# Attention, mixture of experts and gated MLP on one core: outputs spread over VectorE's round, token sums' low parts on GpSimd, column totals on TensorE, the last projection by halves

### What does this kernel compute?

```python
# attention: causal window of 128 positions, plus the first 4 positions for all
scores = scale * (q @ k.T)
scores = where(is_sink | in_window, scores, -1e9)
a = exp(scores - max(scores)); a = a / (sum(a) + 1e-9)
x = (a @ v)                         # heads side by side: N=1536, D=512

# router and experts
logits = x @ w_gate                 # N x 8
P = exp(logits - logits.max())
for _ in range(8):
    P /= P.sum(1, keepdims=True) + 1e-9
    P /= P.sum(0, keepdims=True) + 1e-9     # the column totals
    P *= N / E
for e in range(E):
    out += P[:, e:e+1] * (maximum(out_of_attention @ w1[e], 0) @ w2[e])

# gated MLP
y = ((x @ w_a) * (x @ w_b)) @ w_out
```

### Which lines change?

In attention VectorE's output operations are spread one by one behind the four copies. The low parts of the token sums go to GpSimd, which makes those of a pair two pairs later. The column totals become a product with a matrix of ones on TensorE, issued inside the projections, and the row and column scaling is spread one step per projection over two groups with at most five steps in the first. The scaling of `acc` by the first gate stands in two pieces further ahead in step 1. In the last group the first halves of three projections stand ahead of the last P4 product, and the other halves follow in the order 3, 4, 5, 0, 1, 2. New semaphores and the tile `ones` (128x128 float32) go with it; their declarations are left out here.

```diff
         L_BANK = ((4, 5), (6, 7))
         LT_BANK = 7
+        TOTAL_BANK = 1
+        LAST_BANK = (6, 7, 0, 1, 2, 4)
         Y_BANK = 6
...
 
 
-            for t in range(TILES):
-                sp.wait_ge(s["out_acc"], HTILES * (KT - B) + t + 1)
+            for x in range(TILES):
+                t = x if x < HTILES else HTILES + ORDER[x - HTILES]
+                sp.wait_ge(s["out_acc"], HTILES * (KT - B) + x + 1)
                 sp.dma_start(out_rows[:, t, :], acc[:, t, :]).then_inc(s["out_sent"], 16)
...
             nc.gpsimd.memset(vz[:], 0.0).then_inc(s["sink_zero"], 1)
             nc.gpsimd.memset(ident[:], 0.0).then_inc(s["ident_zero"], 1)
+            nc.gpsimd.memset(ones[:], 1.0).then_inc(s["ones_ready"], 1)
             pool.wait_ge(s["ident_zero"], 1)
...
                 nc.gpsimd.tensor_tensor(s4, a12, s2, ALU.subtract).then_inc(s["s_sum"], 1)
 
-            def column_total(it):
-                pool.wait_ge(s["csum_part"], it + 1)
-                nc.gpsimd.partition_all_reduce(ctot[:], csum[:], P, RADD).then_inc(s["csum_all"], 1)
+            def token_parts_lo(p):
+
+                i, b = divmod(p, B)
+                k = i % 2
+                if i < 2:
+                    pool.wait_ge(s["t_hi"], p + 1)
+                    nc.gpsimd.tensor_tensor(xol[:, 4, k, b, :], x32[:, 5, k, b, :],
+                                            xoh[:, 4, k, b, :].bitcast(F32), ALU.subtract).then_inc(s["t_lo"], 1)
+                else:
+                    pool.wait_ge(s["t_hi"], 4 + 2 * (p - 4) + 1)
+                    nc.gpsimd.tensor_tensor(xol[:, 5:7, k, b, :], x32[:, 5:7, k, b, :],
+                                            xoh[:, 5:7, k, b, :].bitcast(F32), ALU.subtract)
+                    pool.wait_ge(s["t_hi"], 4 + 2 * (p - 4) + 2)
+                    ins = nc.gpsimd.tensor_tensor(xol[:, 2, k, b, :], x32[:, 2, k, b, :],
+                                                  xoh[:, 2, k, b, :].bitcast(F32), ALU.subtract)
+                    if i == KC - 1:
+                        ins.then_inc(s["x_ready"], 1)
...
                         sink_columns(p + 2)
                     normalise(p, own[2:])
+                    if p >= 2:
+                        token_parts_lo(p - 2)
                 pool.wait_ge(s["qk_lo"], 2 * PAIRS)
+                weight_sums(0, 0)
+                token_parts_lo(PAIRS - 2)
...
                                allow_small_or_imprecise_dtypes=True).then_inc(s["d_pos"], 1)
                 pool.wait_ge(s["d_lo"], 2 * GROUPS + 2)
-
-            weight_sums(0, 0)
+                weight_sums(0, 0)
+
             weight_sums(0, 1)
+            token_parts_lo(PAIRS - 1)
             weight_sums(1, 0)
             pool.wait_ge(s["lmax_part"], 1)
             nc.gpsimd.partition_all_reduce(gmax[:, 1:2], gmax[:, 0:1], P, RMAX).then_inc(s["lmax_all"], 1)
-            for it in range(ITERS):
-                column_total(it)
             weight_sums(1, 1)
...
                 mm.then_inc(s["logits"], 1)
 
+            def column_total(it):
+                pe.wait_ge(s["csum_part"], it + 1)
+                if it == 0:
+                    pe.wait_ge(s["ones_ready"], 1)
+                nc.tensor.matmul(ps[:, TOTAL_BANK, 0:E], ones[:], csum[:], start=True, stop=True)\
+                    .then_inc(s["csum_all"], 1)
+
             def turn_sums(v):
...
                 product(name, sub, pi).then_inc(s["prod"], 1)
 
-            def project(n, pi, k, subs):
+            def project(n, pi, k, subs, total=None):
...
                     elif k == 3 and sub == 0:
                         pe.wait_ge(s["h_lo"], H_CREDIT + 8 * g + 8)
+                    if sub == 1 and total is not None:
+                        column_total(total)
                     for m in (2 * sub, 2 * sub + 1):
...
             def group(n, pi, opening=False, closing=False):
                 for name in ("P1", "P5", "P2", "P6", "P3", "P7"):
+                    if name == "P2" and isinstance(n, int):
+                        if n == 0 and pi == 1:
+                            pe.wait_ge(s["csum_part"], 5)
+                        elif n == 1 and pi == 0:
+                            pe.wait_ge(s["gate_now"], 1)
                     unit_product(name, n, 0, pi)
...
                     turn_sums(0)
                     turn_sums(1)
-                project(n, pi, 0, (1,))
+                project(n, pi, 0, (1,), total_in(n, pi, 0))
                 if closing:
...
                         turn_sums(2 * k)
                         turn_sums(2 * k + 1)
-                    project(n, pi, k, (0, 1))
+                    project(n, pi, k, (0, 1), total_in(n, pi, k))
+
+            def total_in(n, pi, k):
+
+                if isinstance(n, int) and n == 0:
+                    if pi == 0 and k >= 2:
+                        return k - 2
+                    if pi == 1 and k == 0:
+                        return 4
+                    if pi == 1 and 2 <= k <= 4:
+                        return k + 3
+                return None
...
                 mm.then_inc(s["z_ps"], 1)
 
+            def project_last(m, tiles):
+
+                k = KT - 1
+                t = STEPS2 - 1
+                for tt in tiles:
+                    half, at = divmod(tt, 3)
+                    toks = slice(at * P, (at + 1) * P)
+                    if at == 0:
+                        pe.wait_ge(s["g_lo"], 4 * k + ((1, 2), (4, 3))[m][half])
+                    if m == 0 and tt == 0:
+                        pe.wait_ge(s["out_acc"], HTILES * k)
+                        pe.wait_ge(s["kept_a"], 4 * KT)
+                    if m == 0 and tt == 5:
+                        pe.wait_ge(s["add_b"], 3 * k + 1)
+                    mm = three_pass(ps[:, LAST_BANK[tt], :], hh[:, m, half, toks], hl[:, m, half, toks],
+                                    w2h[:, 2 * (t % 2) + m, :], w2l[:, 2 * (t % 2) + m, :], m == 0, m == 1)
+                    if m == 1:
+                        mm.then_inc(s["z_ps"], 1)
+
             FULL = ("P1", "P5", "P2", "P6", "P3", "P7")
...
                 if k + 1 < KT:
                     gated_product("P1", 0, k + 1)
-                gated_product("P4", 1, k)
-                if k + 1 < KT:
+                    gated_product("P4", 1, k)
                     for name in FULL[1:]:
                         gated_product(name, 0, k + 1)
-                project2(k, 0)
-                if k + 1 < KT:
+                    project2(k, 0)
                     gated_product("P4", 0, k + 1)
-                for tt in range(1, HTILES):
-                    project2(k, tt)
+                    for tt in range(1, HTILES):
+                        project2(k, tt)
+            project_last(0, (0, 1, 2))
+            gated_product("P4", 1, KT - 1)
+            project_last(0, (3, 4, 5))
+            project_last(1, (3, 4, 5))
+            project_last(1, (0, 1, 2))
...
                 last_hi(n, 1, pi)
                 if opening:
-                    token_parts_hi(PAIRS - 1)
                     gate_exp()
...
                             ws_hi(n + 1, sub, (j,))
 
+            token_parts_hi(PAIRS - 1)
             ws_hi(0, 1, (0, 1, 2))
...
                 nc.vector.tensor_copy(pt[:, 1, i, 0:w], ps[:, T_BANK + 1, 0:w]).then_inc(s["turn_dve"], 1)
 
-            def outputs(p):
+            def output_step(p, x):
 
                 i, b = divmod(p, B)
                 k = i % 2
                 early, late = ps[:, O_BANK, 0:HT], ps[:, O_BANK + 1, 0:HT]
                 t1, t2, t3, t4 = (x32[:, o, k, b, :] for o in (5, 5, 2, 6))
-                dve.wait_ge(s["out_hi"], 2 * p + 1)
-                nc.vector.tensor_tensor(xol[:, i // 2, k, b, :], early, xoh[:, i // 2, k, b, :].bitcast(F32),
-                                        ALU.subtract)
-                dve.wait_ge(s["out_hi"], 2 * p + 2)
-                if i < 2:
+                if x == 0:
+                    dve.wait_ge(s["out_hi"], 2 * p + 1)
+                    nc.vector.tensor_tensor(xol[:, i // 2, k, b, :], early, xoh[:, i // 2, k, b, :].bitcast(F32),
+                                            ALU.subtract)
+                elif x == 1 and i < 2:
+                    dve.wait_ge(s["out_hi"], 2 * p + 2)
                     nc.vector.tensor_tensor(t1, x32[:, 2, k, b, :], early, ALU.subtract).then_inc(s["out_lo"], 1)
-                    return
-                nc.vector.tensor_tensor(t2, late, t1, ALU.subtract).then_inc(s["t_sum"], 1)
-                nc.vector.tensor_tensor(xol[:, 3, k, b, :], late, xoh[:, 3, k, b, :].bitcast(F32), ALU.subtract)
-                nc.vector.tensor_tensor(t3, late, t3, ALU.subtract)
-                dve.wait_ge(s["t_sum"], p - 3)
-                nc.vector.tensor_tensor(t4, early, t2, ALU.subtract).then_inc(s["out_lo"], 1)
-
-            def token_parts_lo(p):
-
-                i, b = divmod(p, B)
-                k = i % 2
-                if i < 2:
-                    dve.wait_ge(s["t_hi"], p + 1)
```

(82 more changed lines are left out.)

### What does the profiler show before the change?

How to read it: one execution, slowest core, us unless ns; L and a number is a source line. 1 busy time by engine, 2 the same in 40 slices (tenths; PEclk the granted TensorE clock), 3 DMA queues, 4 the chain that set the end, 5 groups by cost and what they waited for, 6 DMA issues and landing times.

```text
span 1469.1 us, 20683 instructions
## 1 busy us (share of the span) xinstructions
PE 1407.6 (96%) x7384; PEld 1255.3 (85%) x7384; DVE 802.6 (55%) x1597; ACT 500.4 (34%) x1085; POOL 208.6 (14%) x284
## 2 busy tenths in 40 slices
PE   5886988999999999999999999999999999999998
PEld 4665877889988899988899988899888989999997
DVE  7886654545454444545445454444545566656664
ACT  5764222223232232322223232232322343332331
POOL 3322101101010110101101011010101321111100
PEclk9987998999999999999999999999999999999999
DMA  4221101010010100001000010100001001011002
GB/s 151 85 63 38 43 15 43 16 43 30 29 34 28 52 29 29 29 29 57 27 30 29 29 57 15 43 29 29 29 29 44 15 30 44 17 42 44 29 1 86
DMA packets 49725, 56.47 MB, mean 38 GB/s; under 512 B 2432, under 2 KB 37376, under 8 KB 49664
## 3 DMA queue, kind: packets, MB, share of 16 engines
q1 hardware_dynamic: 44768, 53.26, 11.3%
q10 hardware_dynamic: 4896, 2.41, 0.6%
HBM read 52.51 MB, written 3.15 MB: 38 GB/s over the span
## 4 chain that ended last, share of the span: by engine, by line
PE 89%; DVE 5%; ACT 3%; issue 2%; POOL 0%; DMA 0%; DVEq 0%; POOLq 0%; ACTq 0%
PE ps L601 29%; PE ps L603 29%; PE ps L602 29%; ACT pr L897 2%; PE ps L545 1%; DVE pr L1227 1%; PE ps L626 1%; PE ps L664 1%; DVE pt L1236 0%; ACT pt L906 0%; PE ps L519 0%; DVE pr L1201 0%; DVE acc L1513 0%; DVE w2l L1190 0%; DVE wsl L1190 0%
## 5 line engine op out<-in xcount | busy, mean ns | idle before, releaser
L601 PE MATMUL ps<-xoh,wsh 128*128 128x384 f32 x1232 | 414.4, 336 | 2.8 <-DVE xol L1519 2.1
L603 PE MATMUL ps<-xol,wsh 128*128 128x384 f32 x1232 | 413.2, 335 | 0.0
L602 PE MATMUL ps<-xoh,wsl 128*128 128x384 f32 x1232 | 413.0, 335 | 0.0
L601 PE MATMUL ps<-w2h,hh 128*128 128x512 f32 x912 | 361.7, 397 | 15.1 <-DVE acc L1500 10.1
L603 PE MATMUL ps<-w2l,hh 128*128 128x512 f32 x912 | 360.6, 395 | 0.0
L602 PE MATMUL ps<-w2h,hl 128*128 128x512 f32 x912 | 360.6, 395 | 0.0
L1503 DVE SCALAR_TENSOR_TENSOR acc<-ps,g_now,acc 128x512 f32<-128x512 f32 x180 | 134.9, 750 | 200.4 <-PE ps L603 200.4
L601 PEld LDWEIGHTS ps<-xoh,wsh 128*128 128x128 f32 x1232 | 231.9, 188 | 7.4 <-issue 2.3
L602 PEld LDWEIGHTS ps<-xoh,wsl 128*128 128x128 f32 x1232 | 231.8, 188 | 3.7
L603 PEld LDWEIGHTS ps<-xol,wsh 128*128 128x128 f32 x1232 | 231.8, 188 | 0.0
L601 PEld LDWEIGHTS ps<-w2h,hh 128*128 128x128 f32 x912 | 172.4, 189 | 54.2 <-DVE acc L1500 11.8
(11 more groups left out here) (140 smaller groups left out, 1334.9 us busy)
## 6 DMA issues: line engine op xcount, KB each, us to landing
raw<-in_w_dram SPq DMA_DIRECT2D x32, 512.0 KB, 3.5
raw<-in_w_dram SPq DMA_DIRECT2D x16, 1024.0 KB, 5.1
rk<-in_k_dram SPq DMA_DIRECT2D x8, 384.0 KB, 4.5
rq<-in_q_dram SPq DMA_DIRECT2D x8, 384.0 KB, 5.4
raw<-in_w_a_dram SPq DMA_DIRECT2D x6, 512.0 KB, 3.5
raw<-in_w_b_dram SPq DMA_DIRECT2D x6, 512.0 KB, 3.8
raw<-in_w_out_dram SPq DMA_DIRECT2D x6, 512.0 KB, 3.5
out_dram<-acc SPq DMA_DIRECT2D x12, 256.0 KB, 2.0
```

The lines of the kernel that those rows point to most:

```text
L601: nc.tensor.matmul(o, ah, bh, start=first, stop=False, skip_group_check=True)
L602: nc.tensor.matmul(o, al, bh, start=False, stop=False, skip_group_check=True)
L603: return nc.tensor.matmul(o, ah, bl, start=False, stop=last, skip_group_check=True)
```

### How fast was the old version?

| | |
|---|---|
| median of 3 runs | 1472.44 us (1471.27 to 1473.92) |
| profiled execution | 1470.91 us, span 1469.1 us |
| TensorE busy | 1407.6 us, 96% |
| VectorE, ScalarE, GpSimd busy | 802.6, 500.4, 208.6 us |
| 20 to 140 us: TensorE, VectorE, GpSimd busy | 95.2, 98.9, 39.4 of 120 us |
| 200 to 220 us: TensorE busy | 15.7 of 20 us, granted clock 1.00 |
| 220 to 240 us: TensorE busy | 14.8 of 20 us, granted clock 0.74 |
| GpSimd subtract or add, 128x256 float32 | 737 ns |
| TensorE transpose of 128x128 float32 | 333 ns |
| VectorE add of 128x512 in the last projection | 690 ns |

### Did it help?

The edit saved 1.3% of the run time.

The changed kernel takes 1453.97 us (median of 4 runs, 1452.21 to 1455.97), the kernel before 1472.72 us beside it: the ratio is 0.9873, with a 95% interval of 0.9856 to 0.9891. It is faster by 18.7 us, where 22 were forecast. A second measurement of it gave 1453.3 us and a ratio of 0.9877 (0.9862 to 0.9892).

The account below looks back on a forecast made before the run. The kernel was taken as bound almost everywhere by TensorE, busy 1407.6 of 1469.1 us. Savings of 10 + 3 + 8 + 2 = 23 us off 1472.4 gave 1449; the forecast was 1450 us, range 1441 to 1460.

Parts of the forecast that it names:

- the router: Column totals moved from GpSimd to TensorE end about 12 us of waits and slow passes, less 2 for products: net -10 us.
- Attention: Copies ahead of output steps and eight low parts (8.2 us) off VectorE save about half of TensorE's 13.7 us waits: -8.
- the totals' way to GpSimd and back: Router: each of eight column totals goes through GpSimd and back; TensorE stands 10.1 us behind VectorE's copy into acc.
- The price of the eight products: Router: eight small products with a weight load on TensorE cost about 0.25 us each, 2 us in all.
- The clock term: Router: TensorE's passes at 225 to 230 us run at 0.43 instead of 0.23 us, some 2.4 us more for twelve.
- Gating of acc ahead of the adds: Gating acc in two pieces ahead of the last adds removes most of 3.1 us of waits: -3 us.
- The end: Projections cover waits of 1.9 us for the last low part and 0.7 before; output transfers may be held up: -2.
- The rival of the prediction: GpSimd's late low parts delay first logits and normalised scores, TensorE waits for column sums, clock drops: 1479 us; slower: chance 0.03.

### Why was the prediction right, and which of its terms were not?

The forecast was 1450 us; 1454.0 was measured. The direction and the size hold, and all four terms of the sum have the right sign. The largest source of the gain of 18.7 us is the router: 10.0 us are lost when the column totals alone go back to GpSimd, and 7.6 us is its share by the marks of the two traces. Attention follows with 5.9 us when it is undone, 6.4 us by the marks.

**The router (forecast -10): about right in size, its mechanism only half.** With the eight column totals put back on GpSimd, and nothing else, the changed kernel takes 1464.0 instead of 1454.0 us. The forecast named the totals' way to GpSimd and back as the cause. It is not: with the totals on GpSimd the projections of the first batch came every 2.66 us, with the totals on TensorE every 3.01 us. What cost the time is what stands behind the last total in GpSimd's program: the sums of weights for the next step. GpSimd's timeline before the change:

```profile
212.94 0.76 POOL L439 PARTITION_ALL_REDUCE ctot<-csum  x1 [3.93 <-DVE csum L1453]
220.97 0.71 POOL L430 TENSOR_TENSOR sst<-raw 128x256 f32<-128x256 f32 x1 [7.26 <-issue]
```

and after it:

```profile
163.63 0.57 POOL L506 PARTITION_ALL_REDUCE gmax<-gmax  x1 [13.04 <-DVE gmax L1492]
205.49 0.73 POOL L435 TENSOR_TENSOR sst<-raw 128x256 f32<-128x256 f32 x1 [41.29 <-DVE wsl L1334]
```

Before, the wait of these sums (for VectorE's split, ended at 210.2 us) was over, but an all-reduce stood ahead of them until 213.7 us, and another 7.26 us passed before they began. ScalarE and VectorE split the sums, VectorE's next add to `acc` stood behind that in its own order, and TensorE waited for the add: sums, split, add, product, four engines in a row. One all-reduce whose result nobody reads, put ahead of the same sums in the changed kernel, shows it alone: 7.83 us of idle time on GpSimd, and 1458.3 instead of 1454.0 us. Whether the totals could have stayed on GpSimd with the weight sums in another place, no run shows. By the marks of the two traces alone the router brings 7.6 us (9.1 in the second batch of step 0, less 1.5 in the first) and not 10: the new spread of the scaling steps puts the last total 10.75 us behind the first add of its batch when it is on GpSimd, where it had been 7.5 us before, so that undoing the totals alone costs more than the change of both brought.

The Trainium skill, "GPSIMD Engine Reference", section "Instruction dispatch", says that the first call to a freshly loaded kernel of this engine pays a load of its code of about 6 us that no instruction in a profile shows. The three gaps here are 6.9 to 7.8 us and likewise unnamed; that they are such a load, no run here shows.

The price of the eight products was forecast as 0.25 us each; the spacing grew by 0.35 us for each projection that holds one (two passes of 128x128 by 128x8, 0.28 us busy together). The clock term was right: between 220 and 240 us the granted clock was 0.74 before, behind a stand of TensorE of 8.0 us; after, its longest stand between 200 and 240 us is 0.8 us, and the clock is 1.00, 2.4 GHz throughout.

**Gating of acc ahead of the adds (forecast -3): right by the traces.** The waits of 3.1 us are gone, and step 1 alone brings the changed kernel 3.6 us further ahead (14.0 at the end of step 0, 17.6 at step 2). No run undid it alone.

**Attention (forecast -8): right in direction, 2 us too large.** With the output operations in a block and the low parts on VectorE again, and all else changed, the kernel takes 1459.2 us, against 1453.3 on the same chip: 5.9 us. The forecast took two causes together, and only one of them pays. Putting the copies of turned weights ahead of the output operations is the gain, 7 to 9 us: without it the kernel takes 1460.7 us, and TensorE again waits 9.5 us for the copies. The other cause, 8.2 us of low parts moved from VectorE to GpSimd, was sized by what leaves VectorE and not by what it does to the rest. VectorE's normalising between 20 and 140 us, before, after, and with the low parts back on VectorE (line, engine, operation, shapes, count | busy us, mean ns | idle before):

```profile
L1227 DVE TENSOR_SCALAR pr<-pr,esum 128x272 f32<-128x272 f32 x48 | 14.5, 371 | 0.2
```

```profile
L1296 DVE TENSOR_SCALAR pr<-pr,esum 128x272 f32<-128x272 f32 x48 | 22.1, 528 | 0.2
```

```profile
L1274 DVE TENSOR_SCALAR pr<-pr,esum 128x272 f32<-128x272 f32 x48 | 14.5, 371 | 0.2
```

The same 48 operations take 7.6 us more beside GpSimd's subtractions: nearly all of the 8.2 us is given back. The last pair shows it at its worst. In the changed kernel eight of them (VectorE's timeline) run

```profile
116.49 6.03 DVE L1296 TENSOR_SCALAR pr<-pr,esum 128x272 f32<-128x272 f32 x8
```

beside these of GpSimd (its timeline, in the same kernel):

```profile
117.11 1.95 POOL L452 TENSOR_TENSOR xol<-x,xoh 128x768 fp32r<-128x768 f32 x1 [1.89 <-ACT xoh L998]
119.02 1.05 POOL L455 TENSOR_TENSOR xol<-x,xoh 128x384 fp32r<-128x384 f32 x1
120.04 0.78 POOL L435 TENSOR_TENSOR sst<-raw 128x256 f32<-128x256 f32 x1
120.89 0.72 POOL L437 TENSOR_TENSOR raw<-raw 128x256 f32<-128x256 f32 x1
```

Before the change the same eight ran almost alone (one GpSimd operation of 0.74 us was beside them):

```profile
121.85 2.60 DVE L1227 TENSOR_SCALAR pr<-pr,esum 128x272 f32<-128x272 f32 x8
```

And the low parts fall just where TensorE waits for the normalised weights: 3.8 us of waits with them on GpSimd, 0.5 with them on VectorE. There they come behind the normalising and hold up the next copies instead, for which TensorE then waits 2.5 us and not 0.2. With the low parts back on VectorE the kernel took 1449.8 us, 3.5 to 4.1 us less than as changed. So the move brought nothing. Most likely it cost time, but less surely than the medians say: the two intervals meet, and in attention the traces show only 1.6 to 2.1 us of it (the experts' first product at 142.6 us, not at 144.2 or 144.7).

The Trainium skill, "SBUF — State Buffer", section "Who interferes with whom", says that VectorE's copy, cast and tensor_scalar can run in a mode that takes both port pairs, one of which it shares with GpSimd, and that whoever comes second is blocked for the whole instruction. The trace agrees: 6.03 against 2.60 us for the same eight tensor_scalar operations. In which mode they ran, no row shows.

Part of the gain also went into other waits of TensorE. The forecast took only half of the copies' waits because ScalarE and the score products follow closely, and that was right: the wait behind ScalarE's share of the copies grew from 6.9 to 10.0 us. And the last output operation of a pair now stands at the end of VectorE's round, and the weighing of the next pair waits for the same bank: in the changed kernel it begins at 100.76 us, behind that operation's end at 100.66 us. These waits come to 5.4 us with the spread order and to 1.2 us with the block. (The forecast put VectorE's share of busy time there at 83%; its row gives 98.9 of 120 us, 82%.)

**The end (forecast -2): right for the last group, but it was paid for in ten others.** From its first ScalarE copy to the end of the span the last group takes 17.9 us instead of 20.9: -3.0. But to have its first low part early in the last group, VectorE's program makes it early in every group after the first. There VectorE waits 0.74 us for ScalarE and works 0.55 us, and its third add into st ends behind the moment at which TensorE wants to begin the last product. VectorE's timeline of one such group, before the change:

```profile
1290.16 0.56 DVE L1624 TENSOR_TENSOR st<-st,ab 128x384 f32<-128x384 f32 x1
1291.58 0.56 DVE L1616 TENSOR_TENSOR st<-ps,st 128x384 f32<-128x384 f32 x1 [0.86 <-PE ps L603]
1292.24 0.56 DVE L1624 TENSOR_TENSOR st<-st,ab 128x384 f32<-128x384 f32 x1
1292.71 0.55 DVE L1616 TENSOR_TENSOR st<-ps,st 128x384 f32<-128x384 f32 x1
```

and of the same group after it:

```profile
1272.02 0.56 DVE L1680 TENSOR_TENSOR st<-st,ab 128x384 f32<-128x384 f32 x1
1273.32 0.56 DVE L1692 TENSOR_TENSOR hl<-st,hh 128x384 fp32r<-128x384 f32 x1 [0.74 <-ACT hh L1144]
1273.80 0.55 DVE L1672 TENSOR_TENSOR st<-ps,st 128x384 f32<-128x384 f32 x1
1274.45 0.56 DVE L1680 TENSOR_TENSOR st<-st,ab 128x384 f32<-128x384 f32 x1
1274.93 0.55 DVE L1672 TENSOR_TENSOR st<-ps,st 128x384 f32<-128x384 f32 x1
```

TensorE's weight loads, right behind that add:

```profile
1275.53 0.19 PEld L623 LDWEIGHTS ps<-xoh,wsh 128*128 128x128 f32 x1 [0.37 <-DVE st L1672]
```

The third add begins 2.55 us behind the start of the first gating before the change (1292.71 - 1290.16), and 2.91 us behind it after (1274.93 - 1272.02). These 0.36 us are what each group then loses, 0.33 us by the starts of TensorE's products, in ten groups. With that one operation put back for all groups but the last, the kernel took 1449.0 us instead of 1453.3 to 1454.0, and the ten groups were 3.5 us shorter. This term was missing in the prediction: it looked at the last group, and the loop's body had been changed for all. In the two traces only 1.9 us of this loss show. Behind the wait that opens the gated MLP (2.1 us in both) the granted clock was 0.93 over 25 us before the change and 1.00 after it; 7% of 25 us is about 1.8 us (an estimate), which hides the rest. Nothing in the change explains this difference of the clock, so that part of the gain of the two traces is luck.

**The rival of the prediction** (late low parts, a stalled GpSimd, TensorE waiting for column sums, 1479 us) had one true part, GpSimd's cost to the normalised weights. TensorE waited only 0.9 us for column sums, and the first logits came no later.

**The sum.** By the marks of the two traces: attention up to the first add 6.4 us (forecast 8), the router 9.1 - 1.5 = 7.6 (10), gating 3.6 (3), the gated MLP 3.0 in the last group less 1.9 in those ahead of it, 1.1 (2): 18.7 us against 23. The shortfall is spread over three terms: the router, attention and the end. The early low part, which the forecast left out, lost more in ten groups (3.5 us) than the reordered last group brings (3.0 us).

### What carries over to other kernels?

Price an operation moved to another engine by what it does there and beside it, not by what it frees: here 8.2 us taken off VectorE came back as 7.6 us of slower work on the same engine. When a wait follows a short operation in another engine's program, look at what stands behind that operation in the program, not only at who reads its result. And when the last turn of a loop is tuned, ask what the edit does in all the others, where the idle time that would hide it may be a third of a microsecond.

### What did the runs show of the hardware that was not expected?

- GpSimd stood 6.9, 7.3 and 7.8 us between the end of an all-reduce over partitions and its next ordinary operation, three times in three kernels. In the changed kernel the same step, from the all-reduce of the logits' maximum at 163.63 us to the weight sums at 205.49 us, shows no gap of its own: it has 41.29 us of waiting in which one can have passed. From one total's all-reduce to the next there is none: it began about 0.1 us behind VectorE's column sums. For the way from ordinary work to an all-reduce no run decides: the only such all-reduce began 0.14 us behind VectorE's maximum, but GpSimd had stood 13 us before it.
- VectorE's tensor_scalar on 128x272 took 0.33 us on average beside an idle GpSimd and 0.75 us beside GpSimd's subtractions (eight in 2.60 and in 6.03 us).
- A product of 128x128 by 128x8 in float32 between projections costs TensorE 0.35 us, more than one pass of 128x512 in the three-pass form (0.23 us from start to start).
